# First head pair of a bucketed attention kernel: loads and mask copies on two queues, a second bits buffer, another order on VectorE, idle products on TensorE

### What does this kernel compute?

```python
# q, k, v: (2, 8, 768, 64); proj: (64, 6)
q_bits = einsum(q, proj) > 0;  k_bits = einsum(k, proj) > 0
q_bucket = sum(q_bits * 2**arange(6)); k_bucket = sum(k_bits * 2**arange(6))
scores = where(q_bucket[:, None] == k_bucket[None, :], q @ k.T / sqrt(64), -1e9)
attn = softmax(scores)
x = attn @ v              # then soft MoE (phi, w1, w2), then (h - tanh(h)) @ w_out, h = x @ w_in
```

### Which lines change?

For the first pair, the loads into the upper partitions, the constants and the query rows of the masks are issued by ScalarE, the rest by SyncE; `v` and `phi` are issued after the key masks of head 0. The bits of head 1 of the first pair have their own buffer. VectorE stages and scales bits ahead of the low halves. TensorE runs products of a zeroed tile with itself, which nothing reads, around the first projections and scores. The wait for `phi` moves to its first use.

```diff
+    bits_h1 = nc.alloc_sbuf_tensor_at("bits_h1", [P, HALF], F32R, offset=at[0] + 4 * S)
...
+        def bits_of(pair, h):
+            return bits_h1 if (pair, h) == (0, 1) else bits
...  (SyncE)
-            load_raw(1, 0, 0)
-            load_raw(0, 0, 0)
+            def first_raw(side, h, r0):
+                sp.dma_start(raw[r0:r0 + D, side, h], (q, k)[side][0, :, h, :]).then_inc((q_loaded, k_loaded)[side][h], 16)
+            def copy_qa(h):
+                sp.wait_ge(q_hi[h], 1)
+                sp.dma_start(qk[0:D, 0, QA, h].bitcast(F32), qk[D:P, 0, QB, h].bitcast(F32)).then_inc(qa_copied[h], 16)
+            def first_key_masks(h):
+                sp.wait_ge(bits_scaled, h + 1)
+                for a in range(2):
+                    sp.dma_start(qk[D:D + 32, 0, KA, h, a * HALF:(a + 1) * HALF].bitcast(F32),
+                                 bits_of(0, h)[32 * a:32 * a + 32, :].bitcast(F32)).then_inc(masks_in[h], 16)
+            first_raw(1, 0, 0)
+            first_raw(0, 0, 0)
             sp.dma_start(proj32[:, :], proj).then_inc(c_proj, 16)
-            sp.dma_start(const[:, :], consts).then_inc(c_const, 16)
-            load_raw(1, 1, 0)
-            load_raw(0, 1, 0)
+            for side in (1, 0):
+                for r0 in (0, D):
+                    first_raw(side, 1, r0)
+            copy_qa(0)
+            first_key_masks(0)
             load_v(0)
             sp.dma_start(phi8[:, :, :, :], phi).then_inc(c_phi, 16)
+            copy_qa(1)
+            first_key_masks(1)
...
-            place_masks(0)
             load_v(1)
             next_raw(1)
...  (GpSimd, its first instruction)
+            pool.memset(x[:, 0:P], 0.0).then_inc(x_zeroed, 1)
...  (ScalarE)
+            def first_query_masks(h):
+                act.wait_ge(bits_staged, h + 1)
+                for a in range(2):
+                    act.dma_start(qk[D:D + 32, 0, QA, h, a * HALF:(a + 1) * HALF].bitcast(F32),
+                                  bits_of(0, h)[D + 32 * a:D + 32 * a + 32, :].bitcast(F32)).then_inc(masks_in[h], 16)
+            first_raw(1)      # raw[D:P, side, 0], upper partitions of head 0
+            first_raw(0)
+            act.dma_start(const[:, :], consts).then_inc(c_const, 16)
             for h in range(2):
                 high_k(0, h)
                 high_q(0, h)
+                first_query_masks(h)
...  (VectorE; stage_bits(0, 1) no longer waits for masks_in[0])
-            low_k(0)
-            low_q(0)
             dve.wait_ge(c_const, 16)
             stage_bits(0, 0)
             scale_bits(0)
-            low_q(1)
+            low_k(0)
+            low_q(0)
             stage_bits(0, 1)
             scale_bits(1)
+            low_q(1)
             dve.wait_ge(ones_set, 1)
             row_max(0)
...  (TensorE)
+            def warm_up(n):
+                for _ in range(n):
+                    pe.matmul(ptp[:, 0:P], x[:, 0:P], x[:, 0:P], start=True, stop=True)
+            pe.wait_ge(x_zeroed, 1)
+            warm_up(8)
             pe.wait_ge(c_proj, 16)
             take_bits(0, 0)
+            warm_up(6)
             take_bits(0, 1)
+            warm_up(9)
             scores(0)
+            warm_up(9)
             pe.wait_ge(c_const, 16)
-            pe.wait_ge(c_phi, 16)
```

More of the change, by code:

```diff
@@ L183, in sem @@
             return ctx.enter_context(nc.semaphore(name))
+        x_zeroed = sem("x_zeroed")
         c_const, c_phi, c_proj = sem("const_loaded"), sem("phi_loaded"), sem("proj_loaded")
@@ L489, in copy_ot, with first_raw @@
                 act.activation(xt[:, n % LT], ox[:, 0:P], ACT.Copy).then_inc(ot_copied, 1)
+            def first_raw(side):
+                act.dma_start(raw[D:P, side, 0], (q, k)[side][0, :, 0, :]).then_inc((q_loaded, k_loaded)[side][0], 16)
+            def first_query_masks(h):
[6 more added lines that the diff above has]
+            act.dma_start(const[:, :], consts).then_inc(c_const, 16)
             for h in range(2):
@@ L637, in stage_bits @@
                 dve.wait_ge(bits_done, 2 * pair + h + 1)
-                if h or pair:
+                if (pair, h) == (1, 0):
+                    dve.wait_ge(masks_in[0], 64)
+                elif pair:
                     dve.wait_ge(masks_in[1 - h], 64 * (pair + h))
-                dve.tensor_scalar(bits[:, :], mb[:, 0:HALF], 0.0, bit_shift, ALU.is_gt, ALU.add).then_inc(bits_staged, 1)
+                dve.tensor_scalar(bits_of(pair, h)[:, :], mb[:, 0:HALF], 0.0, bit_shift, ALU.is_gt, ALU.add).then_inc(bits_staged, 1)
             def denominators(n):
@@ L705, in scale_bits @@
                 dve.wait_ge(bits_staged, h + 1)
-                dve.tensor_scalar(bits[0:D, :], bits[0:D, :].bitcast(F32), MASK, None, ALU.mult).then_inc(bits_scaled, 1)
-            low_k(0)
-            low_q(0)
+                mine = bits_of(0, h)
+                dve.tensor_scalar(mine[0:D, :], mine[0:D, :].bitcast(F32), MASK, None, ALU.mult).then_inc(bits_scaled, 1)
             dve.wait_ge(c_const, 16)
@@ L941, in turn_output @@
                 pe.wait_ge(bits_staged, bits_before[n])
+                if n == LT - 1:
+                    pe.wait_ge(c_phi, 16)
                 if n % LT == LT - 1:
```

### What did one profiled run look like?

How to read it: one execution, slowest core, us unless ns; L and a number is a source line. 1 busy time by engine, 2 the same in 40 slices (tenths; PEclk the granted TensorE clock), 3 DMA queues, 4 the chain that set the end, 5 groups by cost and what they waited for, 6 DMA issues and landing times.

```text
span 475.2 us, 9780 instructions
## 1 busy us (share of the span) xinstructions
PE 448.6 (94%) x3509; PEld 356.7 (75%) x3509; DVE 348.5 (73%) x775; ACT 348.9 (73%) x669; POOL 164.7 (35%) x224
## 2 busy tenths in 40 slices
PE   2599999999999999999998999899999999999996
PEld 0488888888888888888897533465677888888885
DVE  2477686776777777767774527449999999998992
ACT  3288787887878888788774117048899999999961
POOL 1044342553425424255000010005664374437430
PEclk9999999999999999999999999999999999999999
DMA  8634818448194482822926999990000200020002
GB/s 217 164 86 118 278 43 253 136 117 273 44 241 151 106 272 52 226 81 38 365 76 249 385 387 386 386 332 0 1 1 1 80 10 2 0 86 3 3 0 88
DMA packets 33840, 68.16 MB, mean 143 GB/s; under 512 B 3328, under 2 KB 5504, under 8 KB 33792
## 3 DMA queue, kind: packets, MB, share of 16 engines
q1 hardware_dynamic: 33792, 67.54, 45.3%
HBM read 58.09 MB, written 3.15 MB: 129 GB/s over the span
## 4 chain that ended last, share of the span: by engine, by line
PE 85%; DVE 6%; DMA 5%; ACT 2%; SPq 1%; issue 1%; POOL 0%; DVEq 0%; ACTq 0%
PE b L932 15%; PE b L917 13%; PE b L906 9%; PE b L1095 8%; PE b L1097 8%; PE b L1096 8%; PE b L907 7%; DMA ring_b<-in_w 3%; PE b L1019 3%; PE b L889 3%; PE b L944 2%; PE b L1082 2%; PE b L1059 2%; DVE gg L828 1%; DVE gg L819 1%; PE b L946 1%
## 5 line engine op out<-in xcount | busy, mean ns | idle before, releaser
L677 DVE TENSOR_REDUCE st<-b 128x1 f32<-128x768 f32 x96 | 91.4, 952 | 61.6 <-PE b L907 61.5
L431 POOL TENSOR_TENSOR uu<-uu,sq 128x256 f32<-128x256 f32 x94 | 76.0, 829 | 107.4 <-ACT uu L537 107.4
L474 ACT ACTIVATE probs<-b,st 128x768 f32<-128x768 f32 x96 | 94.9, 988 | 18.2 <-DVE st L680 15.0
L485 ACT ACTIVATE pt<-b 128x512 f32<-128x512 f32 x96 | 56.8, 592 | 35.9 <-PE b L917 35.8
L906 PE MATMUL b<-qk 96*128 96x384 f32 x192 | 75.3, 392 | 5.4 <-DMA qk<-bits 5.3
L917 PE MATMUL b<-const,probs 128*128 128x128 f32 x576 | 79.2, 273 | 0.5 <-ACT pt L485 0.5
L1095 PE MATMUL b<-woh,gh 128*128 128x512 f32 x192 | 75.4, 393 | 1.2 <-DVE gl_b L806 1.1
L1096 PE MATMUL b<-wol,gh 128*128 128x512 f32 x192 | 74.8, 389 | 0.0
L917 PEld LDWEIGHTS b<-const,probs 128*128 128x128 f32 x576 | 67.1, 142 | 6.2 <-issue 0.9
L907 PE MATMUL b<-qk 128*128 128x384 f32 x192 | 66.5, 346 | 0.0
L392 POOL TENSOR_TENSOR qk<-raw,qk 64x256 fp32r<-64x256 f32 x42 | 29.5, 724 | 99.5 <-ACT qk L444 99.5
(11 more groups left out here) (124 smaller groups left out, 772.7 us busy)
## 6 DMA issues: line engine op xcount, KB each, us to landing
ring<-in_w SPq DMA_DIRECT2D x16, 1024.0 KB, 8.5
ring_b<-in_w SPq DMA_DIRECT2D x13, 1024.0 KB, 11.4
raw<-in_k SPq DMA_DIRECT2D x32, 192.0 KB, 3.8
raw<-in_q SPq DMA_DIRECT2D x32, 192.0 KB, 4.1
wo_raw<-in_w_out SPq DMA_DIRECT2D x1, 4096.0 KB, 14.8
win<-in_w_in SPq DMA_DIRECT2D x4, 1024.0 KB, 14.4
qk<-qk SPq DMA_DIRECT2D x16, 192.0 KB, 2.5
qk<-bits SPq DMA_DIRECT2D x64, 48.0 KB, 1.9
```

The source lines that it names most:

```text
L431: ins = pool.tensor_tensor(uu[:, r, cols], uu[:, r, cols], sq[:, r, cols], ALU.mult)
L474: act.activation(probs[:, h].rearrange("p (a n) -> p a n", a=2), score[h][:, :].rearrange("p (a n) -> p a n", a=2)[:, :, 0:HALF], ACT.Exp, ...
L485: act.activation(pt[:, n % 2, h, 0:PT_A], ptp[:, 0:PT_A], ACT.Copy).then_inc(pt_a, 1)
L677: dve.tensor_reduce(neg, score[h][:, :].rearrange("p (a n) -> p a n", a=2)[:, :, 0:HALF], AX.XY, ALU.max, negate=True).then_inc(max_done, 1)
```

### What were the times without the change?

| | |
|---|---|
| time, median of 3 runs | 478.95 us (478.03 to 479.68) |
| the profiled execution's own time | 477.02 us |
| its span | 475.2 us |
| TensorE busy | 448.6 us (94%) |
| VectorE busy | 348.5 us (73%) |
| ScalarE busy | 348.9 us (73%) |
| GpSimd busy | 164.7 us (35%) |
| chain that ended last | PE 85%, DVE 6%, DMA 5%, ACT 2% |

### Did it help?

New time over old: 0.9931, so faster.

The changed kernel takes 475.25 us (median of 6, 474.33 to 476.06) against 478.61 us for the kernel before (median of 6, 477.16 to 479.68): a ratio of 0.9931, 95% interval 0.9909 to 0.9952. That is 3.4 us less by the medians.

The account below looks back on a forecast made before the run. The prediction took a serial start-up chain, not TensorE, as the limit: 3.8 us from earlier scores of head 1 plus 0.8 us from faster pace, 478.95 - 4.6 = 474.35 us; forecast 474.4 us, range 472.8 to 476.8.

Parts of the forecast that it names:

- one serial chain that ends with the masks of head 1: Start, before TensorE is gapless from about 24 us: loads, projection, bits, mask DMAs and scores set the time, not TensorE.
- 0.8 us for TensorE's faster pace: First group of scores of head 1: idle products keep TensorE at its faster pace, so it takes 0.8 us less.
- the end near 15 us: Idle products ahead of the scores of head 1 end near 15 us, so those scores start at about 15.1 us.
- The step that two queues start the projection of head 0 at 5.7 us: First loads: issued by two queues, they let the projection of head 0 start at 5.7 instead of 6.85 us.
- The step that q and k of head 1 land near 9.5 us: Loads of head 1: q and k land near 9.5 us, its masks are issued near 11.5 to 12.5 us.
- The step that the DMA engines then set the pace: Before the masks of head 1: some 3.2 MB at 248 GB/s from 2 us on, ending near 14.8 us.
- the start of the scores of head 1: First pair: these scores start at about 15.1 us instead of 18.93 us, which gives 3.8 us.
- The step that the rest moves along: Later stretches, including the one bound by weight loads: loads issued by attention progress move along and give nothing back.
- The strongest case for no gain: Start: head 1's masks land at 18.8 us, idle products add half a microsecond, 479.4 us; chances 0.05 within 0.3%, 0.02 slower.

Follow-up runs that it names:

- the first two groups of products alone: Changed kernel keeping the idle products of groups 8 and 6, without the last two groups (9 and 9) around the scores of head 0; 475.08 us, ratio 0.9937.

### Why was the prediction right in its total and wrong in several of its steps?

**What the time came from.** The prediction read the start as one serial chain that ends with the masks of head 1, and said that a shorter chain moves everything behind it. That held. The main cause is that the masks of head 1 of the first pair land 2.1 us sooner in the traces: their bits are staged at 12.0 instead of 14.0 us, and one DMA issue stands on the chain behind them instead of three, while the landing itself takes 0.9 us longer (kernel without idle products). With all loads, masks, buffer and order of the change but no idle product, the kernel took 474.99 us (ratio 0.9937), the full gain. The parts overlap: added to the kernel before, the second buffer alone gave a ratio of 0.9953 and the split issues alone 0.9969. Taken out of the changed kernel without idle products, the buffer cost nothing clear (0.9942), and with the buffer and the place of v and phi both undone the rest (split issues, loads on two queues, order on VectorE) still gave 0.9940. Neither of these two parts is needed for the gain. How the last three share it was not separated.

**The idle products.** The prediction added 0.8 us for TensorE's faster pace and had the idle products end near 15 us, when the masks of head 1 land. The pace came: the first group of scores of head 1 took 0.72 us in place of 1.63 us. The step that failed is the end near 15 us, by which the products would cost nothing: they stand in program order before these scores and ended at 18.69 us, 2.3 us after the masks had landed, near 16.4 us, and behind the faster scores TensorE stood idle for 0.99 us until ScalarE had the exponentials. Without any idle product the scores started at 16.79 us, at the slow pace and without that idle time. So in the changed kernel the products were worth nothing that can be measured: 475.25 us with them, 474.99 us without. Alone, on the kernel before, they were worth 0.7 us (ratio 0.9986, 0.9973 to 0.9998). They ended late because in the trace TensorE stood idle from 4.8 to 6.8 us and the granted clock fell to half between 8 and 10 us, while idle products ran, so that the nine products from 12.19 us took 3.79 us, and the next nine, at full clock, 2.01 us.

**The loads.** The step that two queues start the projection of head 0 at 5.7 us failed: it started at 6.85 us, as before. The step that q and k of head 1 land near 9.5 us failed too: the projection that waits for the last of them started at 10.68 us, and at 10.55 and 10.15 us in the two traces of the kernel before. The DMA engines were nearly full from 2 us on in both kernels, at 230 to 250 GB/s, so the second queue brought no bandwidth. The Trainium skill, "DMA: Bandwidth & Descriptors", in "Queues, rings and completion order", says that the queues of SyncE and ScalarE run on the same 16 DMA engines; the traces agree, with this projection no sooner on two queues. The prediction used the rate of 248 GB/s for the bytes before the masks of head 1 (14.8 us), but not for these earlier landings. The step that the DMA engines then set the pace held only up to these landings: in the kernel without idle products their share fell to 0.54 from 10 to 12 us, when head 1 was projected and its masks were not yet issued. Projection, staging, scaling and landing follow one another from there, and the masks of head 1 landed near 16.65 us even without idle products, 1.85 us later than the 14.8 us forecast.

**Size.** Forecast was a gain of 4.6 us, measured 3.4 us. The term that was too large is the start of the scores of head 1: 3.8 us sooner was forecast, 2.1 us were seen without the idle products and 0.2 us with them. The total came nearer than its terms, and that was in part luck. By the spans of the traces alone the gain is 1.2 us with and 1.9 us without idle products. Most of the rest is that the median execution of the kernel before is 1.3 to 1.6 us longer than the two that were traced (477.02 and 477.07 us); in the changed kernel the traced one was besides 0.5 us longer than its median. Where the kernel before loses its 1.3 to 1.6 us, no trace shows; it stays open, and with it over a third of the gain. One reading is that both kernels wait for landings that vary, and that the old chain has two of them in series. Late landings do occur (a last q load at 12.1 us and a mask at 16.05 us in the traces of two variants), but that they make the longer executions of the kernel before was only argued.

**Later stretches.** The step that the rest moves along held: a lead of 1.46 us at the end of the attention was 1.34 us behind the stretch bound by the expert weights, whose loads are issued by the attention's progress.

**The strongest case for no gain** had the masks of head 1 queued behind v, phi and the copy until 18.8 us, and half a microsecond of delay by the idle products. They did land slower, 2.8 instead of 1.9 us after the issue, but that took back only 0.9 us. The delay by the idle products was larger than it said, 2.3 us.

### What carries over to other kernels?

Where a start-up stage is a chain of small transfers, shorten what lies between the last load and the last landing (issues behind one another, 0.6 us each here, and buffers that tie one head to another), and count the bytes first, since a second queue brings nothing while the DMA engines are full. Idle products belong where TensorE waits anyhow, not in program order before work that becomes ready meanwhile. Parts of such a change overlap, so undo them one by one and together before one of them is given the credit.

### What did the runs show of the hardware?

- A granted clock of 1.00 in the rows need not mean full pace at the start of a trace. In the kernel before, the stretch at 6 us shows 1.00, yet the first projection takes 1.50 us for what takes 0.85 us from 25.9 us on. Behind eight idle products it took 0.85 us in two traces (the changed kernel, and the first two groups of products alone) and 1.50 us in a third (idle products alone on the kernel before), so eight products here do not assure the faster pace. Where no change of the clock is recorded yet, the pace of the matmuls is the better witness. The Trainium skill, "TensorE: Matmul & The Clock Gate", Part 1, says that half rate is the default and that activity releases it, and that trace events of the clock have been seen to be unreliable; both agree with these rows (the first eight idle products of the changed kernel took 3.78 us at a recorded clock of 1.00, nine of them 2.01 us later on).
- The clock can fall while idle products run: in the changed kernel TensorE was idle from 4.8 to 6.8 us, then busy for most of the time up to 9.66 us, and the granted clock was 0.66 on average from 8 to 10 us and 0.50 from 10 to 14 us. It varies from one execution to the next: the mean over the whole execution was between 0.992 and 1.000 in six of the changed kernel, and between 0.985 and 1.000 in five with the first two groups of products alone.
- The landing of small transfers spreads from one execution to another. In four kernels SyncE began to issue the masks of head 0 between 9.2 and 9.5 us, behind the same loads, v, phi and the copy. The last landed at 13.95 us (before; 13.56 us in its second trace), 13.70 us (two queues for loads, split issues, one buffer, v and phi first), 14.91 us (idle products alone) and 16.05 us (split issues alone). In the last case the share of the DMA engines was 0.13 from 14 to 16 us, so a full load was not the reason; the reason was not seen. A comparison of single traces at the 1 us level is not safe here: with the second buffer alone the trace has the span of the kernel before (475.2 us), and the median is 2.1 us below it.
